# Routing logits of five tile pairs moved from TensorE to VectorE, squares to ScalarE, with the rank products and the zero fill put elsewhere

**Profile.** One profiled execution on the slowest core, in us unless ns is written; L12 is line 12 of the kernel. 1 busy time (PEld: TensorE's weight loads), 2 busy tenths in 40 slices (PEclk: granted clock), 3 DMA queues, 4 the chain that ended last, 5 costly groups with the idle time before them and its releaser, 6 DMA issues.

```text
span 462.4 us, 9958 instructions
## 1 busy us (share of the span) xinstructions
PE 425.8 (92%) x3732; PEld 357.2 (77%) x3732; DVE 290.0 (63%) x684; ACT 219.5 (47%) x327; POOL 50.8 (11%) x70
## 2 busy tenths in 40 slices
PE   2777799999899999999999999999999999999991
PEld 2555698798798988989976888888888888888780
DVE  3567886775686668767695737515622393837951
ACT  2346487635346255372491137326522463738730
POOL 0000000000110101002002211111111111101010
PEclk9988899999999999999999999999999999999997
DMA  8889652599990640901451287713911274765610
GB/s 305 341 313 396 259 169 88 183 405 405 357 363 7 244 166 16 394 1 51 171 210 61 80 334 244 263 45 95 323 62 45 71 232 183 202 234 186 218 29 13
DMA packets 25028, 89.76 MB, mean 194 GB/s; under 512 B 3294, under 2 KB 3422, under 8 KB 24992
## 3 DMA queue, kind: packets, MB, share of 16 engines
q1 hardware_dynamic: 19344, 73.23, 43.2%
q0 software_dynamic: 5360, 16.04, 11.0%
q10 hardware_dynamic: 288, 0.02, 0.0%
HBM read 57.70 MB, written 32.62 MB: 195 GB/s over the span
## 4 chain that ended last, share of the span: by engine, by line
PE 71%; DVE 10%; DMA 9%; issue 4%; ACT 3%; POOL 0%; DVEq 0%; SPq 0%; ACTq 0%; POOLq 0%
PE PS L619 18%; PE PS L636 17%; PE PS L461 11%; PE PS L528 10%; PE PS L511 4%; PE PS L627 3%; DMA RAW<-wmix 2%; DVE EL L1176 2%; PE PS L604 1%; DMA VV<-tiles 1%; DMA QK<-tiles 1%; DMA STC<-ST 1%; DMA FL<-AB 1%; PE PS L549 1%; DVE WLO L1002 1%
## 5 line engine op out<-in xcount | busy, mean ns | idle before, releaser
L1176 DVE TENSOR_TENSOR EL<-ERAW,EH 128x1024 fp32r<-128x1024 f32 x56 | 66.4, 1217 | 5.5 <-ACT EH L840 3.6
L840 ACT ACTIVATE EH<-ERAW 128x1024 fp32r<-128x1024 f32 x56 | 57.6, 1056 | 13.4 <-PE PS L636 8.8
L1252 DVE TENSOR_TENSOR HL<-PS,HH 128x512 fp32r<-128x512 f32 x32 | 22.1, 690 | 55.4 <-ACT HH L854 55.4
L461 PE MATMUL PS<-XHI,WHI 128*128 128x256 f32 x192 | 55.4, 289 | 0.0
L461 PE MATMUL PS<-XLO,WHI 128*128 128x256 f32 x192 | 53.9, 281 | 0.0
L461 PE MATMUL PS<-XHI,WLO 128*128 128x256 f32 x192 | 53.9, 281 | 0.0
L619 PE MATMUL PS<-EH,XSL 128*128 128x512 f32 x128 | 51.9, 405 | 0.0
L619 PE MATMUL PS<-EL,XSH 128*128 128x512 f32 x128 | 50.8, 397 | 0.0
L619 PE MATMUL PS<-EH,XSH 128*128 128x512 f32 x128 | 50.7, 396 | 0.0
L636 PE MATMUL PS<-EH,HH 128*128 128x512 f32 x120 | 50.0, 417 | 0.0
L636 PE MATMUL PS<-EL,HH 128*128 128x512 f32 x120 | 47.2, 393 | 0.0
(11 more groups left out here) (164 smaller groups left out, 819.4 us busy)
## 6 DMA issues: line engine op xcount, KB each, us to landing
ERAW<-wexp SPq DMA_DIRECT2D x56, 512.0 KB, 5.5
expert_rows<-ZR SPq DMA_DIRECT2D x6, 4112.0 KB, 16.7
QK<-tiles SPq DMA_DIRECT2D x12, 768.0 KB, 6.9
VV<-tiles SPq DMA_DIRECT2D x12, 520.0 KB, 6.7
RAW<-wmix POOLq DMA_DIRECT2D x10, 512.0 KB, 5.4
XR<-expert_rows POOLq DMA_DIRECT2D x17, 257.0 KB, 3.0
WGB<-wrows SPq DMA_DIRECT2D x9, 256.0 KB, 5.0
CO<-consts SPq DMA_DIRECT2D x1, 344.0 KB, 4.4
```

The lines of the kernel that those rows point to most:

```text
L461: last = nc.tensor.matmul(PS[q % 2][:, half * 256:half * 256 + 256], w[:, c:c + P], x[:, k, :], start=n == 0, stop=n == 11)
L840: nc.scalar.activation(expert_part(EH1, EH2, w, c), ERAW[c][:], ACT.Copy).then_inc(ehi_done, 1)
L1176: nc.vector.tensor_tensor(expert_part(EL1, EL2, w, c), ERAW[c][:], expert_part(EH1, EH2, w, c).bitcast(F32), ALU.subtract).then_inc(elo_do ...
L1252: nc.vector.tensor_tensor(HL[:, 4 * part:4 * part + 4, :].rearrange("p k n -> p (k n)"), PS[2 + part][:, :], HH[:, 4 * part:4 * part + 4, ...
```

**Old kernel.**

- three runs: 463.55, 469.5, 469.72 us (median 469.5)
- profiled execution: 464.0 us, span 462.4 us
- TensorE matmuls busy: 425.8 us (92%)
- VectorE busy: 290.0 us (63%)
- ScalarE busy: 219.5 us (47%)
- chain that ended last: TensorE 71%, VectorE 10%, DMA 9%

**Reference program.**

```python
# mix, for each token; D = 512, F = 1024, 2 x 768 tokens
k = np.maximum(xk @ w_k, 0.0)
v = k * k @ w_v
r = 1.0 / (1.0 + np.exp(-(xr @ w_r)))
x2 = r * v
# routing
logits = x2 @ w_gate                          # 8 columns
local_gate = sigmoid(x2 @ w_local)            # 1 column
fresh_e = argmax(logits[b, s])
e = fresh_e if s == 0 or local_gate[b, s] < 0.5 else prev_e
p = softmax(logits[b, s])
out[b, s] = p[e] * (np.maximum(x2[b, s] @ w1[e], 0.0) @ w2[e])
```

**Change tried.** Both tiles of pairs 0 to 4 get their logits from `products` on VectorE, in one block of 18 at the head of each step, followed by the flags, and only then by the four low halves of the squares. The transposition of x2 and the logits matmul stay on TensorE for the two tiles of the last pair alone. ScalarE squares twice (`KHI` and, new, the full `KK`), and VectorE only subtracts. The rank matmuls stand behind the whole down step instead of in its middle (in the last step they stay in the middle). Zero fill `j` waits for tile `2j - 1` (fill 1: for two tiles) instead of `2j - 2`, and fill 1 waits at all. In the last step ScalarE's first expert chunk stands behind both squares instead of between them. TensorE's loop over steps 1 to 4 has one step per turn instead of two.

```diff
             for j in range(NPAIR):
-                if j >= 2:
-                    sp.wait_ge(x2_done, 2 * j - 2)
+                if j:
+                    sp.wait_ge(x2_done, max(2 * j - 1, 2))
                 sp.dma_start(XG.rearrange("(e j p s) n -> p j e (s n)", e=NE, j=NPAIR, s=2)[:, j],
...
                 if not first:
                     up(g, 0, False)
-                    logits(2 * g - 2, g - 1, 0, g - 1)
                     up(g, 1, False)
...
                 down(g, 1, first, range(12))
-                if not first:
+                if last:
                     ranks(g - 1)
-                if last:
-                    x2_transposed(2 * g, g, 2, False)
+                    x2_transposed(2 * g, 0, 2, True)
                     down(g, 1, first, range(12, 18))
-                    logits(2 * g, g, 0, g)
+                    logits(2 * g, 0, 0, g)
                     down(g, 1, first, range(18, 24))
                 else:
                     down(g, 1, first, range(12, 24))
-                    x2_transposed(2 * g, g, 2 if odd else 0, first)
+                    if not first:
+                        ranks(g - 1)
...
             def relu_square(g, q, first):
                 act.wait_ge(up_done, 4 * g + q + 1)
                 if not (first and q < 2):
-                    act.wait_ge(kk_done, 4 * g + q - 1)
+                    act.wait_ge(khi_done, 4 * g + q - 1)
...
+                nc.scalar.activation(KK[q][:], KR[q % 2][:], ACT.Square).then_inc(kk_done, 1)
                 nc.scalar.activation(KHI[q][:].rearrange("p a n -> p (a n)"),
                                      KR[q % 2][:], ACT.Square).then_inc(khi_done, 1)
...
                 if not first:
-                    x2_out(g - 1, 0)
                     relu_square(g, 0, False)
                     relu_square(g, 1, False)
                 for q in range(2, 4):
                     relu_square(g, q, first)
...
-                    if last and q == 2:
-                        for j in range(NPAIR):
-                            act.wait_ge(xg_init[j], 16)
-                        expert_hi(0, 6, 0)
                 if last:
+                    for j in range(NPAIR):
+                        act.wait_ge(xg_init[j], 16)
+                    expert_hi(0, 6, 0)
                     expert_hi(0, 7, 0)
...
             def squared(g, q):
...
-                dve.wait_ge(relu_done, n + 1)
+                dve.wait_ge(kk_done, n + 1)
                 dve.wait_ge(khi_done, n + 1)
-                nc.vector.tensor_tensor(KK[q][:], KR[q % 2][:], KR[q % 2][:], ALU.mult).then_inc(kk_done, 1)
-                dve.wait_ge(kk_done, n + 1)
                 nc.vector.tensor_tensor(KLO[q][:].rearrange("p a n -> p (a n)"), KK[q][:],
...
                 if not first:
-                    products(p, 0)
+                    products(2 * p, *range(NE + 1))
+                    products(2 * p + 1, *range(NE + 1))
+                    flags(p)
                     squared(g, 0)
-                    logits_out(2 * p, p)
-                    products(p, 1)
                     squared(g, 1)
-                    products(p, 2)
                 squared(g, 2)
...
-                else:
-                    flags(p)
                 squared(g, 3)
```

**Outcome.** New time over old: 1.0045, so close to no change.

| | kernel before | changed kernel |
|---|---|---|
| median (lowest to highest), 20 runs each | 466.6 us (463.55 to 469.72) | 468.38 us (465.29 to 471.69) |
| ratio | | 1.0045, 95% interval 1.0024 to 1.0067 |
| profiled execution, span | 464.0 us, 462.4 us | 466.07 us, 464.1 us |
| TensorE matmuls busy | 425.8 us | 421.8 us |
| VectorE busy | 290.0 us | 300.7 us |

The account below looks back on a forecast made before the run. The prediction took TensorE's up, gate and down matmuls to set the mix stage's pace from step 2 to step 4. Its terms, -6.2 - 1.3 + 1.5 + 1.0 = -5 us, gave 462.5 us, range 456.5 to 468.5.

Parts of the forecast that it names:

- later loads: Last step of the mix stage: expert loads are released about 3 us later, priced at 1 us.
- Relief of TensorE: Mix stage: transposition (0.44 us) and logits matmuls (0.79 us) of five pairs leave TensorE's chain, 6.2 us saved.
- The wait of 1.8 us for the ranks of step 1: Step 1: the rank wait behind two small transfers should mostly go with fills spread out, counted as 1.3 us saved.
- New wait on the low halves: Steps 1 to 4: TensorE waits for VectorE's last low half, 0.4 us a step, about 1.5 us in all.
- Pacing of the fills: Mix stage: fills issued before the down step ends are gone when flags leave; the flag transfer lands in 2 to 3 us.
- The strongest way to a slower kernel: Mix stage: fills still overlap both small transfers, 6 us each; VectorE's ring becomes 32 us a step, total near 477 us.

**Why the prediction was wrong.**

The forecast was 462.5 us, 5 us faster; the kernel became about 2 us slower (ratio 1.0045, interval 1.0024 to 1.0067; 1.0014, interval 0.9982 to 1.0046, when it was timed again). The median lay inside the range of 456.5 to 468.5 us, at its upper end, but the direction was wrong.

In one profile of each kernel, and by parts: for steps 1 to 4 the sum had -4.7 us, and -3.75 were measured; for the last step it had -0.2 us (1.23 us of TensorE's work less, 1 us for later loads), and +3.85 were measured; 1.5 us more lie before the mix stage, where nothing was forecast. The last step is the largest of the three misses, 4.1 us.

**The main cause.** In the last step of the mix stage the loads of the first expert's weights wait until the routing products are done, because two of their eight buffers lie where some of the gate rows are that the products read. The change put nine more products ahead of that release. Counted from the end of step 4's down products, the loads left at 15.6 us instead of 12.2, and the last step grew from 43.31 us to 47.16: 3.85 us, which ate all of the 3.75 us that steps 1 to 4 had gained (0.37 us of both is only the rank products of step 4, which moved from the one stretch into the other). With the loads of the other six buffers released earlier, and split first, the last step took 43.35 us and the kernel 460.85 us, a ratio to the kernel before of 0.9892 (0.9854 to 0.9931). With nine of the products taken out again in the last step alone, and their logits back on TensorE, it took 42.71 us and 461.39 us, ratio 0.9892 (0.9857 to 0.9928). In the first of these two VectorE still computed all 18 products, so the release was the cost and not the work. Both totals fell by more than the last step gave back (3.8 and 4.5 us); where the rest lies was not shown.

**The step that failed.** The prediction saw that the expert loads are released about 3 us later, and priced that at 1 us, without a reason. They were released 3.5 us later, and the last step grew by 3.85 us. The low price takes for granted some slack that was not there: in the kernel before, the loads stood on the chain that ended last (3.65 us of it), ScalarE waited 4.58 us for the first of them, and VectorE went through the expert low halves from 232.58 to 236 us without a wait, right behind the first loads; with the loads later it waited before four of the first five, 1.39 us before the first. The small transfer of the routing state got slower besides, 3.62 us against 1.9: it now started while the last loads were still moving (401 GB/s from 234 to 238 us). The 1.23 us that TensorE was spared in the last step bought nothing there, since TensorE ran out of work and waited 2.97 us for the one-hot. The Trainium skill, "DMA: Bandwidth & Descriptors", section "Issuing engines are not separate DMA queues", says that transfers started by different engines run on the same 16 DMA engines and interleave; that agrees with this trace, where the small transfer was started by GpSimd and the loads by SyncE.

**What the clock added.** The late one-hot left TensorE idle for 2.97 us before the rank matmuls of the last step, and its granted clock then fell to half (means of 0.56 and 0.59 in the next two stretches of 2 us). In that execution the chain hardly felt it: from the one-hot to the gating of the last tile it took 6.8 us, as before the change. In a second profile of the same kernel the clock stayed at half for about 10 us after an idle stretch of 2.86 us, and the last step took 50.29 us. So 3.85 us is what one execution lost; the second lost 7.0 us. Before the change, and in the two kernels that gave the last step back, TensorE had no such wait for the one-hot, and the windows of this stretch read 1.00. The Trainium skill, "TensorE: Matmul & The Clock Gate", section "What's actually happening", says that the array runs at one of two clocks and falls to the lower after idling; the 0.50 of these windows is the lower one. This case agrees on the two levels, but not every idle stretch of this length was followed by the lower one, as the last section shows.

**Relief of TensorE: right in kind.** The transposition and the logits matmuls, 1.23 us in each of steps 1 to 4, left the chain: 4.9 us of the 6.2 forecast. The wait of 1.8 us for the ranks of step 1 went as well; 1.3 us had been counted.

**New wait on the low halves: right, too small.** It was forecast at 0.4 us a step, 1.5 us in all. VectorE's list came out as forecast: the last low half was ready 17.8 us after the end of the down step before it. TensorE was there earlier and waited about 0.5 us in each of steps 2 to 4, near the forecast, but 1.5 us in step 1, where VectorE first waited 2.54 us for the gate rows to land. That makes 2.9 us. With the 0.37 us of ranks that moved into the last step, -4.9 - 1.8 + 2.9 - 0.4 = -4.2, against a measured -3.75; the remaining 0.4 us is not accounted for.

**Pacing of the fills: right, and worth more than it was given.** With the fills issued as before the change, and all else changed, steps 1 to 4 took 121.09 us instead of 117.59, 1.58 us of it through a granted clock that fell to half in step 2, and the kernel 470.41 us (ratio 1.0083, 1.0049 to 1.0117). The strongest way to a slower kernel, as the prediction named it, was fills that overlap both small transfers. That did not happen: a fill still stood beside the flag transfer of step 1 (5.8 us, and the scan waited 3.70 us for it), but behind it, in steps 2 to 4 and in the last step, no scan waited for a transfer, and a step took 29.25 us. The kernel became slower by a term that the sum had in it with a small price.

**What stays open.** In the first pair of profiles 1.5 us lie before the first square, in unchanged attention code. That start came at 60.70 and 60.89 us without the change and from 61.49 to 64.89 us in five profiles with it. Each of the seven shows a granted clock below 1 there, in varying stretches, but that does not sort them: over the first 60 us its mean is 0.91 in both kernels of the first pair, and 0.86 in the second profile without the change. Whether the change has a part in the later start was not settled.

**What to carry to other kernels.**

When work is moved to an engine with idle time, look in every stage, the last one above all, for what that engine releases: a busy share of 63% says nothing about a transfer that waits for the end of one list. Price a later release in full unless the rows show the consumer waiting for something else. Buffers that share memory with what the moved work reads should be the last to be loaded, and the others should not wait with them.

**What was not expected of the hardware.**

A TensorE wait of 1.80 us (step 2 of the kernel with the change but with the fills issued as before it), and waits of 2.86, 2.86 and 2.97 us (last step of that kernel and of the changed kernel, whose two profiles are counted here), were each followed by a granted clock of half, for some 3 to 10 us, although TensorE had work again at once: 48 down matmuls took 12.94 us instead of 11.36 after the first of them. The length of the wait alone does not decide it: in step 1 of the kernel before, waits of 1.77 us (first profile) and about 2.6 us (second) were followed by 1.00 in every window of 2 us up to 130 us, and so were the changed kernel's waits of 1.50 us in step 1 and 1.09 us in the last step, in the windows next to them. A transfer of 1 or 2 KB took 1.9 to 2.0 us with the DMA engines idle, 2.5 to 4.1 us near the end of the expert loads, and 5.3 to 6.4 us beside a zero fill or in the midst of the loads.
